# Gathered rows turned by VectorE and regrouped by transfers, from slot 5 on, in a routed expert kernel

### Which function is being tuned?

```python
def _moe2_ref(x, w_gate, w_output_gate, w1, w2):        # x: 4608 x 512, w1: 8 x 512 x 1024, w2: 8 x 1024 x 512
    logits = x @ w_gate
    e_idx = np.argmax(logits, axis=1)
    ...
    for e in range(E):
        mask = e_idx == e
        h = np.maximum(x[mask] @ w1[e], 0.0)
        ye = h @ w2[e]
        out[mask] = gate_w[mask, None] * eom[mask, e, None] * ye
```

### What was edited?

Three things change. Hidden rows of slots 2 and 3 are transposed on TensorE again, and the turned and regrouped way begins with slot 4. Gathered rows of slot 5 and later are turned in 32x32 blocks by VectorE, two slots ahead, into `rows_turned`, regrouped into `rows_spread` by four transfers that Pool requests at the end of its slot, and split from there; TensorE doesn't transpose them. The gather into a buffer `xg` waits for VectorE's turn instead of for TensorE's transposes.

```diff
+ARRAYED = 4
+HOPPED = 5
         def on_array(s, last=False):
-            return last or isinstance(s, int) and s < TABLED
+            return last or isinstance(s, int) and s < ARRAYED
+        rows_turned = sb("rows_turned", [P, DM], f32)
+        rows_to = sb("rows_spread", [P, DM], f32)
+        rows_spread = rows_to[:, :].rearrange("p (g k t) -> p g k t", g=4, k=KD)
+        def by_hop(n):
+            return not (isinstance(n, int) and n < HOPPED)
+        def hopped(n):
+            return n - HOPPED + 1
         def moved(s):
-            return s - TABLED + 1
+            return s - ARRAYED + 2
...
             for u in range(begin, 4):
                 step(0, u, lambda k: u + k >= 0)
+            for u in range(4):
+                step(1, u, lambda k: True)
...
-            with eng.Fori(1, last) as c:
+            with eng.Fori(2, last) as c:
...
@@ SyncE @@
-                if has(0) and not final(has):
+                if has(0) and not final(has) and not on_array(s):
                     spread_hidden(s)
...
+            sp.sem_inc(spread_in, 64)
...
@@ TensorE, slot @@
-                if has(1) and not first_late:
+                if has(1) and not first_late and not by_hop(s + 1):
                     next_rows()
...
@@ ScalarE @@
             def rows(s):
-                act.wait_ge(tx_tp, s + 1)
-                copy(xh[:, :, :], quad(S_ps), tx_hi)
+                if by_hop(s):
+                    act.wait_ge(rows_spread_in, hopped(s) * 64)
+                    copy(by_group(xh[:, :, :]), rows_spread, tx_hi)
+                else:
+                    act.wait_ge(tx_tp, s + 1)
+                    copy(xh[:, :, :], quad(S_ps), tx_hi)
...
@@ VectorE @@
             def rows(s):
                 dve.wait_ge(tx_hi, s + 1)
-                less(xl[:, :, :], quad(S_ps), xh[:, :, :], tx_lo)
+                if by_hop(s):
+                    dve.wait_ge(rows_spread_in, hopped(s) * 64)
+                    less(by_group(xl[:, :, :]), rows_spread, by_group(xh[:, :, :]), tx_lo)
+                else:
+                    less(xl[:, :, :], quad(S_ps), xh[:, :, :], tx_lo)
+            def turn_rows(c, u):
+                n = c * 4 + u
+                dve.wait_ge(xg_in[u % 2], uses(c, u, 2) * 16)
+                at_least(dve, rows_spread_in, (hopped(n) - 1) * 64)
+                dve.transpose(rows_turned[:, :].rearrange("p (j k t) -> p k j t", j=4, k=KD),
+                              xg[u % 2].rearrange("p (k f j) -> p k j f", k=KD, j=4)).then_inc(rows_turned_d, 1)
...
+            dve.sem_inc(turned_d, 1)
...
                     relu(s, final(has))
-                    if not final(has):
+                    if not final(has) and not on_array(s):
                         turn(s)
...
                 if has(0):
                     split_pieces(dve, *mid, split_hi, 1, low)
+                if has(2) and by_hop(s + 2):
+                    turn_rows(c, u + 2)
...
@@ Pool @@
             def gather(c, u):
                 wait_alone(pool, rec_in[u % 4], uses(c, u, 4) * 16, passed)
-                wait_alone(pool, tx_tp, c * 4 + u - 1, passed)
+                if by_hop(c * 4 + u - 2):
+                    wait_alone(pool, rows_turned_d, hopped(c * 4 + u - 2), passed)
+                else:
+                    wait_alone(pool, tx_tp, c * 4 + u - 1, passed)
...
+            def spread_rows(n):
+                wait_alone(pool, rows_turned_d, hopped(n), passed)
+                wait_alone(pool, tx_lo, n, passed)
+                for g in range(4):
+                    pool.dma_start(rows_to[:, g * P:(g + 1) * P], rows_turned[g * 32:(g + 1) * 32, :]).then_inc(rows_spread_in, 16)
...
                     load_rec(c, u + 3)
+                if has(2) and by_hop(s + 2):
+                    spread_rows(s + 2)
```

More of the change, by code:

```diff
@@ L269, in build @@
         y_ev, y_half = sems("y_ev y_half")
-        turned_d, spread_in = sems("turned_d spread_in")
+        turned_d, spread_in, rows_turned_d, rows_spread_in = sems("turned_d spread_in rows_turned_d rows_spread_in")
         out_st = [sem(f"out_st{i}") for i in range(4)]
@@ L969, in hidden_low @@
                 if on_array(s, last):
-                    act.wait_ge(g0_tp, TABLED + 1 if last else s + 1)
+                    act.wait_ge(g0_tp, ARRAYED + 1 if last else s + 1)
                     copy(dh[:, 0:4, :], quad(X_ps), g0_hi)
@@ L978, in hidden_up @@
                 if on_array(s, last):
-                    act.wait_ge(g1_tp, TABLED + 1 if last else s + 1)
+                    act.wait_ge(g1_tp, ARRAYED + 1 if last else s + 1)
                     copy(dh[:, 4:8, :], quad(T1), g1_hi)
@@ L1290, in relu @@
                 else:
-                    dve.wait_ge(g1_tp, TABLED)
+                    dve.wait_ge(g1_tp, ARRAYED)
                     at_least(dve, turned_d, moved(s) - 1)
```

### What did one profiled run look like?

One profiled execution on the slowest core, in us unless ns is written; L12 is line 12 of the kernel. 1 busy time (PEld: TensorE's weight loads), 2 busy tenths in 40 slices (PEclk: granted clock), 3 DMA queues, 4 the chain that ended last, 5 costly groups with the idle time before them and its releaser, 6 DMA issues.

```text
span 1037.0 us, 24144 instructions
## 1 busy us (share of the span) xinstructions
PE 988.7 (95%) x7047; PEld 813.9 (78%) x7048; DVE 594.7 (57%) x1180; ACT 402.6 (39%) x732; POOL 249.9 (24%) x457
## 2 busy tenths in 40 slices
PE   7999999999999999999998559999999999999997
PEld 5888888888888888888876448788887888887885
DVE  6887777676676767675556315525455453453731
ACT  6544443444444343444322213324343342342522
POOL 5671312121120212121422011222222222122211
PEclk9999999999999999999999779999999999999999
DMA  9452222222221122210104444536545554454231
GB/s 320 133 182 83 83 83 73 82 82 82 82 67 47 63 81 82 83 56 27 42 32 173 158 147 129 161 104 168 188 132 172 143 174 130 129 174 141 74 91 43
DMA packets 62914, 116.57 MB, mean 112 GB/s; under 512 B 10622, under 2 KB 29694, under 8 KB 62848
## 3 DMA queue, kind: packets, MB, share of 16 engines
q1 hardware_dynamic: 53312, 94.69, 29.5%
q0 software_dynamic: 9248, 20.70, 6.6%
q10 hardware_dynamic: 288, 0.27, 0.1%
HBM read 76.66 MB, written 20.60 MB: 94 GB/s over the span
## 4 chain that ended last, share of the span: by engine, by line
PE 81%; DMA 10%; issue 4%; SPq 2%; ACT 1%; POOLq 1%; POOL 1%; DVE 0%; ACTq 0%; DVEq 0%
PE Y_ps L517 35%; PE H_ps L517 33%; PE X L509 5%; DMA out<-x,slot_rec 3%; PE S L509 3%; DMA slot_rec<-route_table 2%; DMA stage<-in_experts 2%; PE X L664 2%; PE S L648 2%; PE L_ps L635 1%; DMA prob<-x_rows,slot_rec 1%; DMA xg<-x_rows,slot_rec 1%; SPq L457 1%; PE Y_ps L525 1%; PE L_ps L517 1%
## 5 line engine op out<-in xcount | busy, mean ns | idle before, releaser
L517 PE MATMUL Y_ps<-wx,dh 128*128 128x512 f32 (+1 forms) x1184 | 381.6, 404 | 30.6 <-DVE dl L1069 20.8
L517 PEld LDWEIGHTS Y_ps<-wx,dh 128*128 128x128 f32 x1184 | 217.7, 191 | 75.0 <-issue 19.5
L517 PE MATMUL H_ps<-wx,xh 128*128 (+1 forms) x960 | 259.2, 392 | 0.3 <-issue 0.2
L517 PE MATMUL Y_ps<-wx,dl 128*128 128x512 f32 (+1 forms) x592 | 233.9, 395 | 0.0
L517 PEld LDWEIGHTS H_ps<-wx,xh 128*128 128x128 f32 x960 | 178.3, 188 | 37.3 <-issue 1.2
L517 PE MATMUL H_ps<-wx,xl 128*128 (+1 forms) x480 | 148.0, 390 | 0.0
L517 PEld LDWEIGHTS Y_ps<-wx,dl 128*128 128x128 f32 x592 | 112.7, 190 | 25.1
L1069 DVE TENSOR_TENSOR wx<-stage,wx (+1 forms) x58 | 70.3, 1226 | 106.2 <-ACT wx L1035 104.0
L1069 DVE TENSOR_TENSOR dl<-spread,dh 128x512 fp32r<-128x512 f32 x74 | 47.8, 688 | 116.3 <-ACT dh L823 116.2
L517 PEld LDWEIGHTS H_ps<-wx,xl 128*128 128x128 f32 x480 | 90.1, 188 | 18.9
L1496 POOL TENSOR_TENSOR var<-sumsq 128x1 f32<-128x1 f32 x36 | 7.2, 200 | 298.9 <-ACT stage L914 298.9
(11 more groups left out here) (220 smaller groups left out, 1271.7 us busy)
## 6 DMA issues: line engine op xcount, KB each, us to landing
stage<-in_experts SPq DMA_DIRECT2D x64, 512.0 KB, 3.7
spread<-turned SPq DMA_DIRECT2D x148, 128.0 KB
stage<-in_q SPq DMA_DIRECT2D x36, 256.0 KB, 3.9
stage<-in_v SPq DMA_DIRECT2D x36, 256.0 KB, 3.3
x_rows<-x SPq DMA_DIRECT2D x36, 256.0 KB, 2.4
stage<-in_k SPq DMA_DIRECT2D x35, 256.0 KB, 4.8
stage<-in_moe_w_out SPq DMA_DIRECT2D x4, 512.0 KB, 6.3
stage<-in_moe_w_in SPq DMA_DIRECT2D x3, 512.0 KB, 6.5
```

The costliest lines, as they stand in the source:

```text
L517: i = pe.matmul(acc[:, c0:c0 + HALF], x[:, kk, :], w(part, kk * cols + c0), start=first and x is hi and part == 0, stop=last and x is lo)
```

### How long did it take before?

| | before |
|---|---|
| time, median of 3 runs | 1037.96 us (1037.45 to 1043.31) |
| profiled execution: own time, span | 1038.68 us, 1037.0 us |
| granted TensorE clock, mean of the span | 0.984 |
| TensorE matmul busy | 988.7 us, 95% |
| VectorE busy | 594.7 us, 57% |
| ScalarE busy | 402.6 us, 39% |
| Pool busy | 249.9 us, 24% |
| scatters of output rows, mean of one | 40, 1072 ns |
| high part of a weight piece (ScalarE, L1035), mean | 1058 ns |
| hardware queue q1, software queue q0: share of the 16 DMA engines | 29.5%, 6.6% |

### Did it help?

New time over old: 1.1135, so slower.

| | before | after |
|---|---|---|
| time, median of 4 runs each | 1040.62 us (1037.45 to 1043.31) | 1157.08 us (1155.01 to 1159.25) |
| ratio, 95% interval | | 1.1135 (1.1097 to 1.1172) |
| profiled execution: own time, span | 1038.68, 1037.0 us | 1158.67, 1157.1 us |
| TensorE busy, granted clock of the span | 95%, 0.984 | 88%, 0.949 |
| Pool busy | 249.9 us | 332.9 us |

The kernel is 116 us slower. The last line of the table places the loss: the scatters begin at the same time and take 599.2 us instead of 482.8, so all of the 116 us lie in the expert stage (47% of the span before, not the last 40%). Up to the fifth scatter the kernel after is ahead by nearly 5 us (it starts at 627.41 us, before at 632.04); behind it lie 522.1 us instead of 401.4. The next 32 slots take 15.4 us each on average (fifth scatter to 37th, 627.41 to 1120.58 us), before 11.6 us (632.04 to 1002.57).

What follows compares the result with a forecast made beforehand. TensorE was taken to bound the expert stage at 11.4 us a slot; after the change a 13.7 us loop through Pool and ScalarE adds 2.3 us in 35 slots, 80 us, taken as 70 net: 1110 us, range 1066 to 1160.

Steps and rivals of the forecast that it cites:

- TensorE bounds the stage before, with 11.4 us a slot, and leaving out four transposes saves 0.6 us a slot: Expert stage: TensorE works without gaps; dropping the transposes from slot 5 on saves 20 us over some 35 slots.
- Transposing the hidden rows of slots 2 and 3 on TensorE again costs 2 us: Slots 2 and 3 on TensorE: eight hidden transposes each come back, some 2 us in all.
- Pool requests the four transfers behind the scatter's landing and the record load, so the rows come late: End of Pool's turn: rows expected at 760, while the first layer would want to start at 758.2, so TensorE waits.
- ScalarE's order closes a loop of one slot: ScalarE waits for rows before scaling, Pool's next scatter waits for that: 13.7 us against 11.4, 80 us over 35 slots.
- The terms of the loop: Pool, transfers and ScalarE: 0.9, 4.25, 0.6, 2, 3.9, 0.6, about 0.8 and 0.7 us, claimed to total 13.7 us.
- a weight piece: ScalarE, between the high part of the rows and the scaling: about 0.8 us; some slots have none.
- The loop with its smallest terms: Low case for the slot period through Pool, transfers and ScalarE: claimed as 12.1 us.
- The discount from 80 to 70 us: Expert stage: loss taken as 70 us net, since early slots are delayed less and some have no weight piece.
- The range's top: Upper end of the forecast time, 1160 us: contention was to bring the slot period over 15 us.

### Why was the prediction right?

The forecast was slower, 1110 us in 1066 to 1160; measured were 1157 us, near the upper end. The main cause is the one forecast: Pool requests the regrouping of the gathered rows only after its output scatter has landed and the next record is loaded, ScalarE waits for those rows before it scales the next output, and the next scatter waits for that. This loop takes 15.4 us a slot where a slot before took 11.6, set by TensorE; with the four requests moved ahead of the wait and the record load the kernel took 1063.4 us.

- **TensorE bounds the stage before, with 11.4 us a slot, and leaving out four transposes saves 0.6 us a slot.** Right as a reading of the profile before (11.6 us on average over 32 slots). But the saved transposes never show, since after the change TensorE waits for rows in most slots (82.4 us for their low part alone).
- **Transposing the hidden rows of slots 2 and 3 on TensorE again costs 2 us.** Wrong in sign. With that part of the change alone the kernel took 1036.45 us, beside 1041.39 of the kernel before (ratio 0.9947, 0.9924 to 0.997). Something in these slots gains more than the transposes cost; what, the runs don't isolate.
- **Pool requests the four transfers behind the scatter's landing and the record load, so the rows come late.** Right, and this is the main cause. Requested right after the scatter, with the same work, the kernel took 1063.4 us instead of 1157.1: 94 of the 116 us hang on this place in Pool's order. With the new work all done but the rows still taken from TensorE's transposes it took 1050.5 us, so the load of the new work is worth about 14 us over the 1036.5 of the kernel with slots 2 and 3 alone changed.
- **ScalarE's order closes a loop of one slot.** Right by the traces. After the change ScalarE waited for the regrouped rows in each of 32 slots, and its scaling waited for TensorE in 2 of them; before, it waited for TensorE in each of the 21 slots read. With a delay of 1.57 us put before Pool's requests the kernel took 1198.3 us, 41 more: 0.75 of the delay in each of 35 slots, between the 55 us of a one-slot loop and the 27 of a way shared over two. The trace of that kernel shows the same wait for rows in all of 32 slots, and other pieces of the loop that are 0.36 us shorter in sum. What ScalarE's order costs is not settled: with its scaling ahead of the high part the kernel still took 1142.8 us, but there TensorE waits 2.2 to 2.3 us in each slot for a high and a low part that now follow the end of the second layer.
- **The terms of the loop.** Forecast, against the mean of 32 slots: scaling to scatter 0.9 and 1.05; scatter to record load 4.25 and 4.47; record load 0.6 and 0.57; from its end to the rows 5.9 (2 and 3.9) and 5.41; high part 0.6 and 0.63; between it and the scaling 0.8 and 2.60; scaling 0.7 and 0.68. Sum 13.7 and 15.4. The mis-sized term is the time on ScalarE between the high part and the scaling. The forecast had 0.8 us for a weight piece and nothing for the rest. Measured are 1.85 us in the 11 slots that have no piece there and 2.99 in the 21 that have one; a piece takes 1.05 us. In most slots the profile shows no releaser for the idle part (1.95 us before the scaling at 863.19 of the kernel after).
- **Smaller slips in the sums.** Requests of 0.57 us each from 754.2 on put the start of the last at 755.9 and not at 756.2. The loop with its smallest terms, no weight piece and 2.9 us to landing, is 11.95 us and not 12.1. Neither moves the forecast by much.
- **The discount from 80 to 70 us** for early slots and slots without a piece went the wrong way: the loss is 116 us, and 121 from the fifth scatter on.
- **The range's top** ("with contention over 15") was nearly reached, but not by contention. Rows regrouped next to weight loads do come later, 3.5 us behind the last request against 2.0 in slots without such a load; all the same the way from the record load to the rows was shorter than forecast, 5.41 us for 5.9, and ScalarE's term brought the loop above 15.

The Trainium skill ("VectorE: DVE Perf Modes", The three transpose paths) says that VectorE's transpose gives 32x32 blocks only. In this kernel the second half of the work is the transfers that put the blocks in place: beside 1.1 us of VectorE for a turn, the regrouping takes four requests of 0.57 us and on average 2.9 us more until ScalarE can start, for four transposes that took TensorE 0.59 us.

### What carries over to other kernels?

Before work moves from the bounding engine to a transfer, write down what the requester waits for just before it asks, and follow from there to the operand's first use; here four requests stand behind a scatter and the wait for its landing, 4.5 us that have nothing to do with the rows, and 0.6 us saved a slot became 3.8 us lost. Then ask which in-order engine waits for the result, and what that engine owes to the requester: a chain that comes back to its start sets the period by its own length, whatever the busiest engine does. Moving a request to another in-order queue moves the question with it: with SyncE requesting the same transfers the kernel took 1100.3 us, and with ScalarE's scaling and high part swapped 1142.8, each time with other work then waiting in that queue.

### What did the runs show of the hardware that was not expected?

- Between the high part and the scaling, in the 11 slots without a weight piece between them, ScalarE stands idle for 1.4 to 2.3 us. In 9 of them the trace names no releaser ("issue", as the 1.95 us before 863.19 of the kernel after), in 2 it names TensorE. Ahead of a weight piece it is the same (1.74 us before 847.11). The program has register loads and branches for the weight pieces at that place; that they are the cause was not tried. It fits that with the scaling placed ahead of them the high part follows at once, and the 1.8 us stand before the next weight piece (864.22 of that kernel). The idle time was there before the change too (1.81 us ahead of the weight piece at 756.05), off the critical path.
- VectorE's turn of 128x512 takes 1.08 to 1.17 us, nearly as much as the 1.25 us of 128x1024. The small one reads its source with a step of four elements, the large one in sequence; no run separates shape from step.
